# Within-chunk attention products with the values staying, gates by tanh one group at a time

**Profile.** One profiled execution on the slowest core, in us unless ns is written; L12 is line 12 of the kernel. 1 busy time (PEld: TensorE's weight loads), 2 busy tenths in 40 slices (PEclk: granted clock), 3 DMA queues, 4 the chain that ended last, 5 costly groups with the idle time before them and its releaser, 6 DMA issues.

```text
span 993.2 us, 19111 instructions
## 1 busy us (share of the span) xinstructions
PE 980.8 (99%) x7253; PEld 921.1 (93%) x7253; DVE 520.6 (52%) x1066; ACT 323.8 (33%) x666; POOL 174.9 (18%) x162
## 2 busy tenths in 40 slices
PE   9899999999999999999999999999999999999998
PEld 5688887579899999999999999999999999999997
DVE  5777775236565454444444444544444444445444
ACT  2544232132233333333333333333333333333332
POOL 4467752123004300030011002000300030000000
PEclk9799999999999999999999999999999999999999
DMA  6776669892001100200020002000200020000111
GB/s 175 221 252 210 196 206 346 312 304 64 1 1 30 47 0 0 75 1 0 0 74 0 0 0 74 0 0 0 74 0 0 0 74 0 0 1 21 40 40 60
DMA packets 23677, 71.95 MB, mean 72 GB/s; under 512 B 3600, under 2 KB 7440, under 8 KB 21584
## 3 DMA queue, kind: packets, MB, share of 16 engines
q1 hardware_dynamic: 23344, 70.94, 22.5%
q10 hardware_dynamic: 288, 0.39, 0.1%
HBM read 63.72 MB, written 3.93 MB: 68 GB/s over the span
## 4 chain that ended last, share of the span: by engine, by line
PE 98%; ACT 1%; issue 1%; POOL 0%; DVE 0%; DVEq 0%; POOLq 0%
PE bank L893 23%; PE bank L894 23%; PE bank L892 23%; PE bank L882 9%; PE bank L556 4%; PE bank L504 3%; PE bank L474 2%; PE bank L548 2%; PE bank L491 2%; PE bank L1145 1%; PE bank L519 1%; PE bank L1105 1%; PE bank L1124 1%; PE bank L569 1%; PE bank L529 1%
## 5 line engine op out<-in xcount | busy, mean ns | idle before, releaser
L906 DVE SCALAR_TENSOR_TENSOR h_lo<-bank,h_hi 128x384 fp32r<-128x384 f32 x512 | 285.1, 557 | 365.5 <-ACT h_hi L901 365.2
L893 PE MATMUL bank<-w_lo,h_hi 128*128 128x320 f32 x1536 | 474.7, 309 | 0.0
L894 PE MATMUL bank<-w_hi,h_lo 128*128 128x320 f32 x1536 | 474.1, 309 | 0.0
L892 PE MATMUL bank<-w_hi,h_hi 128*128 128x320 f32 x1536 | 473.7, 308 | 0.0
L901 ACT ACTIVATE h_hi<-bank 128x384 fp32r<-128x384 f32 x512 | 251.3, 491 | 509.5 <-PE bank L882 509.5
L894 PEld LDWEIGHTS bank<-w_hi,h_lo 128*128 128x128 f32 x1536 | 288.8, 188 | 0.0
L892 PEld LDWEIGHTS bank<-w_hi,h_hi 128*128 128x128 f32 x1536 | 288.3, 188 | 0.0
L893 PEld LDWEIGHTS bank<-w_lo,h_hi 128*128 128x128 f32 x1536 | 287.8, 187 | 0.0
L882 PE MATMUL bank<-cT,a_buf 128*128 (+1 forms) x512 | 174.1, 340 | 0.0
L882 PEld LDWEIGHTS bank<-cT,a_buf 128*128 128x128 f32 x512 | 96.3, 188 | 3.9 <-issue 3.8
L1434 DVE SCALAR_TENSOR_TENSOR acc<-bank,prob,acc 128x320 f32 (+1 forms) x171 | 92.4, 541 | 3.0 <-PE bank L894 2.9
(11 more groups left out here) (176 smaller groups left out, 492.0 us busy)
## 6 DMA issues: line engine op xcount, KB each, us to landing
s_w<-in_s_w SPq DMA_DIRECT2D x8, 1280.0 KB, 7.7
raw<-in_m_w SPq DMA_DIRECT2D x8, 1280.0 KB, 5.7
nat<-in_nat SPq DMA_DIRECT2D x24, 372.0 KB, 5.0
s_w<-in_s_w SPq DMA_DIRECT2D x16, 512.0 KB, 6.4
m_w<-in_m_w SPq DMA_DIRECT2D x8, 1024.0 KB, 15.1
qk<-in_qk_t SPq DMA_DIRECT2D x48, 160.0 KB
out<-acc SPq DMA_DIRECT2D x8, 480.0 KB, 2.8
s_w<-in_s_w SPq DMA_DIRECT2D x8, 256.0 KB, 6.2
```

What stands on the lines that cost most here:

```text
L892: pe.matmul(dst, h_hi[j % HBUF][:, cols], w2_hi[par][:, j, :], start=j == 0, stop=False)
L893: pe.matmul(dst, h_hi[j % HBUF][:, cols], w2_lo[par][:, j, :], start=False, stop=False)
L894: last = pe.matmul(dst, h_lo[j % HBUF][:, cols], w2_hi[par][:, j, :], start=False, stop=j == FJ - 1)
L906: dve.scalar_tensor_tensor(h_lo[j % HBUF][:, :], bank[6 + j % 2][:, 0:TB], 0.0, h_hi[j % HBUF][:, :].bitcast(F32), ALU.max, ALU.subtract). ...
```

**Starting point.**

| | us |
|---|---|
| median of three runs | 995.25 |
| lowest and highest | 993.14, 996.48 |
| profiled execution, its own time | 994.86 |
| span of its profile | 993.2 |
| TensorE busy in the span | 980.8 (99%) |
| VectorE busy | 520.6 (52%) |
| ScalarE busy | 323.8 (33%) |
| GpSimd busy | 174.9 (18%) |

**Computes.**

```
for t in range(S):                          # B, H, S, D = 4, 8, 768, 40
    m_new = maximum(f[t] + m, i[t])
    C = exp(f[t] + m - m_new) * C + exp(i[t] - m_new) * outer(v[t], k[t])
    n = exp(f[t] + m - m_new) * n + exp(i[t] - m_new) * k[t]
    y[t] = 1 / (1 + exp(-o_gate[t])) * (C @ q[t]) / maximum(abs(n @ q[t]), 1)
x = y as (B * S, H * D)                     # 3072 x 320
x = soft_moe(x, phi, w1, w2)                # 8 experts, 4 slots each
out = sinkhorn_moe(x, w_gate, w1, w2)       # 8 experts over all tokens
```

**Modification.** The output gates are opened group by group as 1 + tanh(x/2), and the factor 2 goes into the denominator. In the within-chunk products the weights move and the values stay, so their result lies turned, with the value's dimension on partitions; ScalarE copies it from bank 4 to SBUF, and TensorE turns it back into bank 4 by four transposes. The spread reads all 128 rows, of which ScalarE has set all but one batch's to zero. Two fewer keep-busy products stand at the start, and the product with the state is scaled ahead of the sum.

```diff
--- before.py
+++ after.py
@@ -86,6 +86,7 @@
     absden = put("absden", [P, H], F32)
     state = [put(f"state{b}", [P, PAIRS, 2, D1], F32) for b in range(B)]
     state_dec = put("state_dec", [P, PAIRS, 2, D1], F32)
+    vT = put("vT", [P, PAIRS, T], F32)
     w2_bytes = FJ * DM * 4
     zone_c = zone_att + 6 * w2_bytes
     assert cursor[0] <= zone_c
@@ -116,6 +117,7 @@
     head_mask = put("head_mask", [P, H], F32)
     pair_mask = put("pair_mask", [P, BH // 2], F32)
     parity = put("parity", [P, 2], F32)
+    batch_mask = put("batch_mask", [P, B], F32)
     assert cursor[0] <= zone_t
 
 
@@ -125,6 +127,7 @@
     xT = put("xT", [P, NK, B, P], F32)
     logT = put("logT", [P, P], F32)
     lmax4 = put("lmax4", [P, B * NSLOT], F32)
+    a_one = [put(f"a_one{i}", [P, T], F32R) for i in range(2)]
     assert NTOK * 4 - 2 * NE * STEP * 4 - NE // 2 * STEP3 * 4 >= cursor[0] - zone_t
     cursor[0] = zone_t + NTOK * 4 - 2 * NE * STEP * 4 - NE // 2 * STEP3 * 4
     assert cursor[0] >= zone_t + 4 * 4 * P * 4
@@ -201,7 +204,8 @@
 
     ps_cum = [shaped(bank[a], PAIRS * T, "s (n t) -> s n t", t=T) for a in range(2)]
     ps_qk = [shaped(bank[2 + a], PAIRS * T, "s (n t) -> s n t", t=T) for a in range(2)]
-    ps_intra = bank[4][:, 2 * D1:2 * D1 + H * D1].rearrange("t (h e) -> t h e", e=D1)
+    ps_vT = shaped(bank[4], PAIRS * T, "e (n t) -> e n t", t=T)
+    ps_intra = bank[4][:, :].rearrange("t (h e) -> t h e", e=LOW)[:, :, LOW - D1:LOW]
     ps_inter = shaped(bank[5], H * D1, "t (h e) -> t h e", e=D1)
     ps_state = shaped(bank[6], PAIRS * D1, "t (n e) -> t n e", e=D1)
     ps_xT = shaped(bank[7], NK * P, "k (c t) -> k c t", t=P)
@@ -271,7 +275,7 @@
 
         for i in range(NG):
             if i + SLOTS < NG:
-                sp.wait_ge(sem("sums_ready"), i + 1)
+                sp.wait_ge(sem("within_done"), i + 1)
                 if i < NCS:
                     sp.wait_ge(sem("share_ready"), i + 1)
                 load_group(i + SLOTS)
@@ -338,9 +342,8 @@
         def open_out(i):
 
             g = tile_of(i)
-            phase = over_phases(i // B)
             pool.wait_ge(sem("num_scaled"), i + 1)
-            pool.wait_ge(sem("sig_ready"), phase + 1)
+            pool.wait_ge(sem("gate_open"), i + 1)
             y = x[:, g, :].rearrange("p (h d) -> p h d", d=D)
             pool.tensor_tensor(y, scaled_num[i % 2][:, :, :], y, ALU.mult).then_inc(sem("y_ready"), 1)
 
@@ -369,12 +372,13 @@
         open_out(NG - 1)
 
     def attention_act(act):
-        def open_gates(phase):
-
-            lo, hi = PHASES[phase]
-            act.wait_ge(sem(f"o_in{phase}"), 16)
-            o = x[:, :, :].rearrange("p (b c) d -> p b c d", c=NC)[:, :, lo:hi, :]
-            act.activation(o, o, ACT.Sigmoid).then_inc(sem("sig_ready"), 1)
+        def open_gate(i):
+
+            act.wait_ge(sem(f"o_in{over_phases(i // B)}"), 16)
+            o = x[:, tile_of(i), :]
+            act.activation(o, o, ACT.Tanh, scale=0.5).then_inc(sem("gate_tanh"), 1)
+            act.wait_ge(sem("gate_tanh"), i + 1)
+            act.activation(o, o, ACT.Identity, bias=1.0).then_inc(sem("gate_open"), 1)
 
         def copy_first(i):
 
@@ -410,6 +414,25 @@
                     act.wait_ge(sem("vw_ready"), min(i - 1, NCS))
                 act.activation(decay[i % 2][:, a, :, :], ps_cum[a], ACT.Exp).then_inc(sem("exp_ready"), 1)
 
+        def copy_turned(i):
+
+            act.wait_ge(sem("within_done"), i + 1)
+            if i >= 1:
+                act.wait_ge(sem("sums_ready"), i)
+            act.activation(vT[:, :, :], ps_vT, ACT.Copy).then_inc(sem("vT_ready"), 1)
+
+        def pick_batch(i):
+
+            b, c = place(i)
+            if b == 0:
+                act.wait_ge(sem("rows_split"), 2 * over_phases(c) + 2)
+            if i == 0:
+                act.wait_ge(sem("batch_masked"), 1)
+            if i >= 2:
+                act.wait_ge(sem("cum_spread"), 2 * (i - 1))
+            act.activation(a_one[i % 2][:, :], a_rows[:, c * T:(c + 1) * T].bitcast(F32), ACT.Copy, scale=batch_mask[:, b:b + 1])\
+               .then_inc(sem("batch_picked"), 1)
+
         def copy_xT(j):
 
             act.wait_ge(sem("x_turned"), j + 1)
@@ -437,33 +460,41 @@
 
         load_gate(act, 1, 0, T)
         load_gate(act, 1, T, S)
+        pick_batch(0)
+        pick_batch(1)
         exps(0)
+        pick_batch(2)
         exps(1)
         for i in range(NG):
             if i >= 3:
                 copy_xT(i - 3)
             if i == 2:
+                copy_turned(i)
                 copy_first(i)
             if i + 2 < NG:
                 exps(i + 2)
             if i == 1:
                 split_gates(1)
+            if i + 3 < NG:
+                pick_batch(i + 3)
+            if i >= 6 and i % B == 2:
+                copy_logits((i - 6) // B)
+            if i == 6:
+                open_gate(i - 1)
+            if i >= 6:
+                open_gate(i)
+            if i != 2:
+                copy_turned(i)
             if i < B and i != 2:
                 copy_first(i)
-            if i == 1:
-                open_gates(0)
+            if 1 <= i < 6:
+                open_gate(i - 1)
             if i == 2:
                 exp_columns(1, bank[5])
-            if i == 3:
-                open_gates(1)
             if i == 5:
                 split_gates(2)
             if i == 6:
                 exp_columns(2, bank[0])
-            if i == 9:
-                open_gates(2)
-            if i >= 6 and i % B == 2:
-                copy_logits((i - 6) // B)
         for j in range(NG - 3, NG):
             copy_xT(j)
         copy_logits(NC - 1)
@@ -477,18 +508,16 @@
 
         def spread(i):
 
-            b, c = place(i)
-            rows = slice(32 * b, 32 * b + 32)
-            if c == 0 and b == 0:
-                pe.wait_ge(sem("rows_split"), 2)
+            c = i // B
+            pe.wait_ge(sem("batch_picked"), i + 1)
+            if i == 0:
                 pe.wait_ge(sem("cum_placed0"), 1)
-            elif b == 0:
-                pe.wait_ge(sem("rows_split"), 2 * over_phases(c) + 2)
+            elif i % B == 0:
                 pe.wait_ge(sem("cum_placed"), c)
             for a in range(2):
                 if i >= 1:
                     pe.wait_ge(sem("exp_ready"), 2 * (i - 1) + a + 1)
-                pe.matmul(ps_cum[a], a_rows[rows, c * T:(c + 1) * T], cum_of[c % 2][rows, a * PAIRS:(a + 1) * PAIRS, :],
+                pe.matmul(ps_cum[a], a_one[i % 2][:, :], cum_of[c % 2][:, a * PAIRS:(a + 1) * PAIRS, :],
                           start=True, stop=True).then_inc(sem("cum_spread"), 1)
 
         def scores(i):
@@ -545,16 +574,25 @@
             flat = state[b][:, :, :, :].rearrange("p n a e -> p (n a e)")
             for n in reversed(range(PAIRS)):
                 lo, hi = max(2 * n - 1, 0) * D1, (2 * n + 2) * D1
-                pe.matmul(bank[5][:, lo:hi], qk[i % SLOTS][0:KW, 0, n, :], flat[0:KW, lo:hi], start=True, stop=True)
+                last = pe.matmul(bank[5][:, lo:hi], qk[i % SLOTS][0:KW, 0, n, :], flat[0:KW, lo:hi], start=True, stop=True)
+            last.then_inc(sem("across_done"), 1)
 
         def within(i):
 
             pe.wait_ge(sem("wts_ready"), 2 * i + 2)
             pe.wait_ge(sem(f"nat_in{i % SLOTS}"), nat_landed(i))
-            for h in reversed(range(H)):
-                v1 = PAIRS * KW + (h + 1) * D1
-                last = pe.matmul(bank[4][:, h * D1:(h + 3) * D1], wts[i % 2][:, h % 2, h // 2, :],
-                                 nt[i % SLOTS][:, v1 - 3 * D1:v1], start=True, stop=True)
+            for n in range(PAIRS):
+                for a in range(2):
+                    end = PAIRS * KW + (2 * n + a + 1) * D1
+                    last = pe.matmul(ps_vT[LOW * a:LOW * a + LOW, n, :], nt[i % SLOTS][:, end - LOW:end], wts[i % 2][:, a, n, :],
+                                     start=True, stop=True)
+            last.then_inc(sem("within_done"), 1)
+
+        def turn_back(i):
+
+            pe.wait_ge(sem("vT_ready"), i + 1)
+            for n in range(PAIRS):
+                last = pe.transpose(bank[4][:, n * P:(n + 1) * P], vT[:, n, :], ident[:, :])
             last.then_inc(sem("sums_ready"), 1)
 
         def share(i):
@@ -583,7 +621,7 @@
                       lastcum[:, lo - 1:lo + 1, :].rearrange("p c j -> p (c j)"), start=True, stop=True).then_inc(sem("cols_turned"), 1)
 
         pe.wait_ge(sem("ones_ready"), 1)
-        keep_busy(pe, 9, bank[7])
+        keep_busy(pe, 7, bank[7])
         pe.wait_ge(sem("ident_ready"), 1)
         spread(0)
         scores(0)
@@ -602,6 +640,8 @@
                 turn_logits((i - 7) // B)
             if i >= 1:
                 pe.wait_ge(sem("sums_read"), i)
+            if i >= B + 1:
+                pe.wait_ge(sem("inter_scaled"), i - B)
             if i == B:
                 pe.wait_ge(sem("ea_ready"), 1)
                 pe.wait_ge(sem("eal_ready"), 1)
@@ -618,6 +658,7 @@
                 turn_columns(1, bank[5])
             if i >= 2:
```

(23 more changed lines are left out.)

**Estimate beforehand.** TensorE was taken to bound the kernel at the change; −3 us steady, −5 and −3 from the gates, 1 to 2 back for the copy, −1 keep-busy, +1 last groups: about −10 us, so 985 us, range 977 to 994.

**After the run.** Change in run time: -0.3%.

| | before | after |
|---|---|---|
| median, us (11 runs each) | 995.38 | 992.28 |
| lowest and highest | 993.14, 997.29 | 989.77, 994.55 |
| ratio to before, 95% interval | | 0.997 (0.9957 to 0.9982) |
| profiled execution, its own time / span | 994.86 / 993.2 | 990.85 / 989.1 |
| TensorE busy in the span | 980.8 (99%) | 967.8 (98%) |

The kernel became 3.1 us faster, where 10 were forecast. The last three rows of the table say where to look: behind the attention stage the two spans are the same to 0.2 us. In the first six groups the new kernel falls 2.9 us behind; in the other eighteen it wins 6.9 us.

The account below looks back on a forecast made before the run.

Parts of the forecast that it names:

- Steady groups: Shorter products, added turns, a shorter spread and leftover copy: −0.15 us a group, −3 us in 20 groups.
- the within-chunk products: In steady groups, 16 instructions alternating between column halves: from 1.82 us to 1.09 us, as the scores take.
- The four turns: Added in each steady group on TensorE: about 0.6 us, since three take 0.49 us.
- the copy: ScalarE's copy in steady groups, 0.9 us with handovers: hides behind share and turn_x, perhaps 0.15 us left over.
- The spread on all rows: Two spread products on all rows instead of 32: 0.66 to about 0.47 us, −0.2 us a group.
- The gates: Early groups, Tanh in Exp's table, four table loads and sigmoid pieces gone: −5 us waits, about −3 us half-speed stretches.
- The way to the other side: If Tanh and Exp share no table, two 1.28 us loads a group: about 1015 us; chance of slower 0.08.
- The copy in the early groups: ScalarE's copy of the products in the early groups takes back 1 to 2 us of the gates' gain.
- The last groups: At the end of attention, no share to hide ScalarE's copy: +1 us.
- the two keep-busy products: Two fewer at the start, where the spread's inputs lie ready some 1.4 us before it starts: −1 us.

**Why the prediction was right in direction and wrong in size.**

The forecast was 985 us, ten below the kernel before; measured were 992.28 us, three below (995.38), inside the range but a third of the gain.

*The main cause* of the outcome is that the change gains in two places and gives most of it back in a third. The gates alone, put into the kernel before, gave 988.98 us: 6.2 us. All the rest of the change together, though it makes every steady group half a microsecond shorter on TensorE (5.5 to 5.0 us), raised that to 992.28 us. The loss lies in the first six groups. By the forecast's own sum the seventh group's within-chunk products should have started some 7.5 us earlier than before; they started at 67.12 instead of 64.18 us, 2.9 us later, and with the gates alone at 62.34. Moving two pieces of ScalarE's work in those groups (the rows it picks for group 4's spread, and its first copy of group 2's sums), without removing an instruction, gave 988.62 us, with the seventh group at 64.22 us. In the eighteen groups behind, the change won 6.9 us, where the forecast had 3 less 1. The two errors, some 10 us too bold in the early groups and 5 us too timid behind them, partly cancel; that the time fell inside the range of 977 to 994 us is in this measure luck.

Part of it is the clock. The mean granted clock over a whole run was 0.989 in the middle of the sixteen runs of the kernel before, 0.9955 with the gates alone (four runs), 0.990 with the whole change (eleven) and 0.993 with the two moves (five). By the estimate (1 - clock) x 2 x span that is 22, 9, 20 and 14 us at half clock. The gates took more than half of it away, and the rest of the change brought it back.

*Steady groups, forecast -0.15 us each and -3 us in all.* The mechanism was right and the sizes timid. On the chain, from which the forecast took its prices, the within-chunk products went from 1.82 to 1.02 us, not to the 1.09 us taken over from the scores. The four turns added 0.58 us, as forecast (0.6). The spread went from 0.66 to 0.47 us, as forecast. The share went from 0.44 to 0.30 us behind the shorter products, which was not forecast, and nothing was left over of the copy, for which 0.15 us stood in the sum: the turns start right behind turn_x. That is -0.5 us a group instead of -0.15. The Trainium skill, in TensorE: Matmul & The Clock Gate, Part 3: Packing small matmuls, says that products on different tiles of the array run at once; 58 ns an instruction instead of 119, from start to start, is in line with it, though no run tells it from the shorter load of 64-column weights.

*The spread on all rows, forecast -0.2 us a group.* Right on the chain, 0.66 to 0.47 us. From start to start the two products take 0.64 instead of 0.66 us, and the difference is that 32-row weights are loaded 0.17 us late behind the turns. With the spread on 32 rows again the kernel took 995.86 us, 3.6 us more, of which its profile shows 2.3 us behind the seventh group's products and 1.5 us ahead of them, where its clock is lower.

*The gates, forecast -5 us of waits and -3 us of half-speed stretches.* Right in mechanism and near in size: 6.2 us, and the mean clock of three of the four runs rose to between 0.995 and 0.998. How the 6.2 us divide between waits and clock is not shown. Of the table loads only one is left in the attention stage, of 1.28 us at its start. The Trainium skill, in ScalarE: Activation LUTs, Table sets: the hidden batching unit, puts tanh into the set of exp; the trace agrees. The way to the other side that the prediction named, a table load at each gate, did not come about.

*The copy in the early groups, forecast to take back 1 to 2 us.* This is the step that failed. It was sized as the copy's own 0.6 us and its handovers. But those groups are not limited by TensorE: they are a ring of ScalarE, GpSimd, VectorE and TensorE, each in program order, in which every engine waits for the others' last result. The change put three things into that ring: a copy and a turn between product and sum, a pick ahead of the spread (ScalarE's copy of the rows with all but one batch's set to zero), and the sums behind the state's growth. The forecast priced only the first; the pick and the order of the sums stood in it at nothing. TensorE's waits that they end are 2.55, 2.43, 0.99 and 1.82 us, and after each of the first two its clock is at half: the scores take 1.82 and 2.01 us instead of 1.09. Before, the same ring had one large idle stretch, from 31.5 to 34.8 us with half a microsecond of work in it, and the half clock behind it. Against the kernel with the gates alone the seventh group's products start 4.8 us later in the profiles; by the medians, 6.2 us of the gates and 6.9 us of the later groups came to only 3.1 us, so that about 10 us were given back, by an estimate that takes the two gains as adding up.

*The last groups (+1 us) and the two keep-busy products (-1 us).* The first came about. From the twentieth group's products to the first mixture the profiles show 31.9 and 31.6 us, 0.3 us won in the last five groups where steady ones win 0.5 us each, so about 2 us less than at the steady rate. ScalarE's copy stands on the chain in the last four, 0.61 us each time, and TensorE waits 0.22 us for it in three of the four. At the start the first spread came at 10.6 instead of 11.9 us, as forecast, but this was not kept: the scores of group 2 waited for their q and k to land (22.5 us before, 22.9 after), and the products of group 1, behind them in TensorE's order, started at 24.5 and 25.1 us.

*What is not settled.* The early losses overlap, so they do not add. Putting the pick behind the copy took the first wait away and alone gave only 1.2 us, since the spread of group 4 still started at 36.0 us, held by the rows that GpSimd places behind its product with group 0's output gate; no run moved that product. Computing the first six groups' products the old way, with their sums ahead of the state's growth, on top of the two moves gave 985.86 us (four runs, 982.63 to 993.26), and the order of the sums in two groups alone 988.15 us; the intervals of both overlap that of the two moves (988.62), so that what either is worth is open. In the profiled execution of each, 6.3 us or more went in the experts, to a wait of TensorE of about 3 us behind a VectorE operation that met a GpSimd one, and to lower clock; whether this happens in each execution was not tried. Why the clock is lower in some executions of one kernel than in others is not shown either.

**What to carry to other kernels.**

A change that shortens the limiting engine's work pays where that engine is the limit. Count groups, and ask of each stage which wait ends last: in the fill of a pipeline a new copy costs more than its length, since it queues in program order behind work that waits for something else, and idle TensorE time can be paid twice, by the clock behind it. Compare the mean clock of all runs, not of the profiled one alone. Whether the fill wants the old form of the computation and the steady stage the new is worth a run of its own; here it is not settled. When a wait is removed and the time stays, look for the next instruction that starts at the same time as before; that is the one which holds the place.

**What the runs showed of the hardware that had not been expected.**

- Products in full float32 with 64-column weights, alternating between two halves of the array's columns, start every 58 ns an instruction (0.93 us for 16) with 128 moving columns. With 128-column weights and 123 moving columns they start every 119 ns.
- A load of 32-row weights behind full-height transposes came 0.17 us late, with "issue" ahead of it; a full-height load in the same place did not. In the chain of waits this shows as a longer spread (0.66 against 0.47 us), in the starts as a longer step before it.
- A VectorE operation of 0.36 us with both inputs in SBUF took 5.50 and 5.82 us in two executions, where it began within a GpSimd subtraction of 5.7 us over SBUF, and 2.50 and 2.06 us in the kernel before and the changed one, where it began within GpSimd's cast of 2.32 us. In each case it ended with GpSimd's. The Trainium skill, in SBUF — State Buffer, Who interferes with whom, says that a VectorE instruction with two SBUF inputs contends with a GpSimd instruction that reads SBUF, and that the port pair the two share is an exclusive lock; the traces agree. Where such a pair meets depends on when the stage before ends, so that a kernel which reaches the experts earlier can lose several microseconds there.
- The granted clock fell to half (1.2 of 2.4 GHz) after idle stretches of about 2.5 us in the early groups, and came back while TensorE was busy. But idle time and the fall do not go together one to one. With waits of 0.99 and 1.82 us (54 to 59 us in the changed kernel) the clock stayed at full, and with the sums put ahead of the state's growth it did so after a wait of 2.04 us. In the kernel before it fell after a wait of 0.82 us (53 us, products with the state of 1.93 us behind it), with group 4's pick moved behind the copy it fell after a wait of 1.81 us (products of 1.97 us at 60 us), and in three executions between 200 and 210 us (0.83, 0.83 and 0.91) with TensorE busy throughout. Runs of one kernel differ by some microseconds with it: with the gates alone 986.22 us at a mean clock of 0.998 and 992.94 us at 0.990.
